# Slots named by 64 columns and six blocks, and places summed before they meet the limit

## The diff under test

A slot number within an expert (0 to 383) was split into a column of 128 and a third; it is now split into a column of 64 and one of six blocks. The one-hot `at_q` has 64 columns for each tile, and `send_names` makes two matmuls for each tile, one for each half of the output's partitions. `assign` no longer compares the place of every expert and class with a limit: it multiplies places with the candidates, sums them, and compares the sum with the token's own limit, which a new step `limits` computes after the first cut of a phase. The pair `w_out` is allocated in front of `w_in` rather than behind it, among the tensors that live through both stages. The diff:

```diff
--- before.py
+++ after.py
@@ -32,6 +32,7 @@
 TILES = N // PT
 KC = DM // 128
 CAP = N // E
+H1, H2 = F1 // 128, F2 // 128
 PICK = 2 * D + E
 WF = PAIRS * (PT + 1)
 PART = 1024
@@ -61,6 +62,7 @@
 
     def __init__(self, ctx, nc):
         self.raw = ctx.enter_context(nc.sbuf_tensor("raw", [128, 2, PART], F32))
+        self.w_out = [ctx.enter_context(nc.sbuf_tensor("w_out" + n, [128, H2, DM], F32R)) for n in ("_hi", "_lo")]
         self.w_in = [ctx.enter_context(nc.sbuf_tensor("w_in" + n, [128, KC * F2], F32R)) for n in ("_hi", "_lo")]
         self.loaded = [ctx.enter_context(nc.semaphore(f"loaded{i}")) for i in range(2)]
         self.split_hi = ctx.enter_context(nc.semaphore("split_hi"))
@@ -478,10 +480,12 @@
 
 
 J = 64
+Q = 64
+SIDES = PT // Q
+BLOCKS = CAP // Q
 ROUNDS = 5
 BIG = 1e38
 BASE = 4096
-H1, H2 = F1 // 128, F2 // 128
 MIDS = H1 + H2
 ET = CAP // PT
 WARM = 22
@@ -506,8 +510,8 @@
         self.one_to_J, self.rank = sb("one_to_J", [128, J]), sb("rank", [128, E])
         self.not_run = sb("not_run", [128, E])
         self.fill, self.limit = sb("fill", [128, E]), sb("limit", [128, E])
-        self.to_127, self.tile_no = sb("to_127", [128, 128], BF16), sb("tile_no", [128, TILES])
-        self.part_no, self.third_no = sb("part_no", [128, 1]), sb("third_no", [128, ET])
+        self.to_Q, self.tile_no = sb("to_Q", [128, Q], BF16), sb("tile_no", [128, TILES])
+        self.part_no, self.block_at = sb("part_no", [128, 1]), sb("block_at", [128, BLOCKS])
         self.open_logits, self.choice = sb("open_logits", [128, TILES, E]), sb("choice", [128, TILES, E], BF16)
         self.value, self.first = sb("value", [128, TILES]), sb("first", [128, TILES])
         self.low, self.steps = sb("low", [128, ROUNDS + 1]), sb("steps", [128, ROUNDS])
@@ -530,9 +534,9 @@
         pool.iota(self.not_run[:, :], [[-1, E]], base=E, channel_multiplier=0, **iota)
         pool.iota(self.fill[:, :], [[CAP, E]], base=BASE, channel_multiplier=0, **iota)
         pool.iota(self.limit[:, :], [[CAP, E]], base=BASE + CAP, channel_multiplier=0, **iota)
-        pool.iota(self.to_127[:, :], [[1, 128]], base=0, channel_multiplier=0, **iota)
+        pool.iota(self.to_Q[:, :], [[1, Q]], base=0, channel_multiplier=0, **iota)
         pool.iota(self.tile_no[:, :], [[1, CHUNKS], [CHUNKS, B]], base=0, channel_multiplier=0, **iota)
-        pool.iota(self.third_no[:, :], [[1, ET]], base=0, channel_multiplier=0, **iota)
+        pool.iota(self.block_at[:, :], [[Q, SIDES], [PT, ET]], base=0, channel_multiplier=0, **iota)
         pool.iota(self.part_no[:, :], [[0, 1]], base=0, channel_multiplier=1, **iota)
         pool.memset(self.ones[:, :], 1.0)
         pool.memset(self.full[:, :], 0.0)
@@ -577,7 +581,7 @@
 
 
         w_in = [x[:, :].rearrange("p (k f) -> p k f", k=KC) for x in weights.w_in]
-        w_out = pair("w_out", [128, H2, DM])
+        w_out = weights.w_out
         w1, w2 = pair("w1", [128, KC, F1]), pair("w2", [128, H1, DM])
         rows = sb("rows", [PT, ET, DM])
         xT, yT = pair("xT", [128, KC, CAP]), pair("yT", [128, KC, CAP])
@@ -591,7 +595,7 @@
         open_logits = tables.open_logits
         choice = tables.choice
         rank, one_to_J, not_run, fill, limit = tables.rank, tables.one_to_J, tables.not_run, tables.fill, tables.limit
-        to_127, tile_no, part_no, from_p, ones = tables.to_127, tables.tile_no, tables.part_no, tables.from_p, tables.ones
+        to_Q, tile_no, part_no, from_p, ones = tables.to_Q, tables.tile_no, tables.part_no, tables.from_p, tables.ones
         restart, shares, slot, waiting = tables.restart, tables.shares, tables.slot, tables.waiting
         bound, need, three, zeros = tables.bound, tables.need, tables.three, tables.zeros
         best = sb("best", [128, TILES])
@@ -602,17 +606,19 @@
         pick_base, expert = sb("pick_base", [128, 1]), sb("expert", [128, 1], I32)
         high, passed = sb("high", [128, 1]), sb("passed", [128, 1])
         cuts = sb("cuts", [128, J])
-        at_q = sb("at_q", [128, TILES, 128], BF16)
-        above = at_q[:, 0:TILES // 2, :].rearrange("p t (h j) -> p (t h) j", h=2)
+        at_q = sb("at_q", [128, TILES, Q], BF16)
+        assert J == Q
+        above = at_q
         full_of, full = sb("full_of", [J, E], BF16), tables.full
         rest = sb("rest", [J, E])
         sure, maybe = sb("sure", [128, TILES]), sb("maybe", [128, TILES])
         cand = sb("cand", ECT, BF16)
-        upto, place, got = sb("upto", ECT), sb("place", ECT), sb("got", ECT, BF16)
-        slot_i, slot_q, slot_t = sb("slot_i", [128, TILES], I32), sb("slot_q", [128, TILES], I32), sb("slot_t", [128, TILES], I32)
-        q_f, t_f = sb("q_f", [128, TILES]), sb("t_f", [128, TILES])
-        at_t = sb("at_t", [128, TILES, ET])
-        names = sb("names", [128, TILES, 2, ET], BF16)
+        upto, place = sb("upto", ECT), sb("place", ECT)
+        slot_i, slot_q = sb("slot_i", [128, TILES], I32), sb("slot_q", [128, TILES], I32)
+        q_f, block_f = sb("q_f", [128, TILES]), sb("block_f", [128, TILES])
+        at_block = sb("at_block", [128, TILES, BLOCKS])
+        names = sb("names", [128, TILES, 2, BLOCKS], BF16)
+        own_limit, held = sb("own_limit", [128, TILES]), sb("held", [128, TILES])
         ids_f, new_ids = sb("ids_f", [128, ET]), sb("new_ids", [128, ET])
 
         ps = ctx.enter_context(nc.psum_tensor("ps", [128, 8, 512], F32))
@@ -836,6 +842,11 @@
                                        first[:, :].unsqueeze(2).to_broadcast(TE), ALU.is_equal))
                 link(dve.tensor_tensor(value[:, :], best[:, :], waiting[:, :], ALU.min))
 
+            def limits(e):
+
+                link(dve.tensor_tensor(open_logits[:, :, :], choice[:, :, :], tile_wide(limit[:, :]), ALU.mult))
+                link(dve.tensor_reduce(own_limit[:, :], open_logits[:, :, :], AX.X, ALU.add))
+
             def cut(e, r):
 
                 link(dve.tensor_scalar(cuts[:, :], one_to_J[:, :], steps[:, r:r + 1], low[:, r:r + 1], ALU.mult, ALU.add))
@@ -872,9 +883,6 @@
                 dve.tensor_tensor(cand[:, :, 0, :], by_expert, sure[:, :].unsqueeze(1).to_broadcast(over_e), ALU.mult)
                 dve.tensor_tensor(cand[:, :, 1, :], by_expert, maybe[:, :].unsqueeze(1).to_broadcast(over_e),
                                   ALU.mult).then_inc(cand_ready, 1)
-
-            def ect(ap):
-                return ap.unsqueeze(2).to_broadcast([128, E, 2 * TILES])
 
             def flat(ap):
                 return ap[:, :, :, :].rearrange("p e c t -> p e (c t)")
@@ -899,11 +907,11 @@
             def assign(e):
 
                 link(dve.tensor_tensor(flat(place), flat(upto), W, ALU.add))
-                link(dve.tensor_tensor(flat(got), flat(place), ect(limit[:, :]), ALU.is_lt))
-                link(dve.tensor_tensor(flat(got), flat(got), flat(cand), ALU.mult))
-                link(dve.tensor_tensor(flat(place), flat(place), flat(got), ALU.mult))
+                link(dve.tensor_tensor(flat(place), flat(place), flat(cand), ALU.mult))
                 link(dve.tensor_reduce(slot_add[:, :], place[:, :, :, :].rearrange("p e c t -> p t (e c)"), AX.X, ALU.add))
-                link(dve.tensor_tensor(slot[:, :], slot[:, :], slot_add[:, :], ALU.add))
+                link(dve.tensor_tensor(held[:, :], slot_add[:, :], own_limit[:, :], ALU.is_lt))
+                link(dve.tensor_tensor(held[:, :], held[:, :], slot_add[:, :], ALU.mult))
+                link(dve.tensor_tensor(slot[:, :], slot[:, :], held[:, :], ALU.add))
 
             def update(e):
 
@@ -916,21 +924,20 @@
 
             def name(e):
 
-                over_t = [128, TILES, ET]
+                over_block = [128, TILES, BLOCKS]
                 link(dve.tensor_scalar(slot_i[:, :], slot[:, :], pick_base[:, 0:1], None, ALU.subtract))
-                link(dve.tensor_scalar(slot_q[:, :], slot_i[:, :], 127, None, ALU.bitwise_and))
-                link(dve.tensor_scalar(slot_t[:, :], slot_i[:, :], 7, None, ALU.logical_shift_right))
+                link(dve.tensor_scalar(slot_q[:, :], slot_i[:, :], Q - 1, None, ALU.bitwise_and))
                 link(dve.tensor_copy(q_f[:, :], slot_q[:, :]))
-                link(dve.tensor_copy(t_f[:, :], slot_t[:, :]))
-                link(dve.tensor_tensor(at_t[:, :, :], tables.third_no[:, :].unsqueeze(1).to_broadcast(over_t),
-                                       t_f[:, :].unsqueeze(2).to_broadcast(over_t), ALU.is_equal))
-                link(dve.tensor_tensor(names[:, :, 0, :], at_t[:, :, :], tile_no[:, :].unsqueeze(2).to_broadcast(over_t), ALU.mult))
-                link(dve.tensor_scalar(names[:, :, 1, :], at_t[:, :, :], part_no[:, 0:1], None, ALU.mult))
+                link(dve.scalar_tensor_tensor(block_f[:, :], slot[:, :], pick_base[:, 0:1], q_f[:, :], ALU.subtract, ALU.subtract))
+                link(dve.tensor_tensor(at_block[:, :, :], tables.block_at[:, :].unsqueeze(1).to_broadcast(over_block),
```

(15 more changed lines are left out.)

## What the kernel has to compute

```python
def _moe_ref(x, w_gate, w1, w2):            # x: 3072 x 384, the attention's output
    cap = N // E                             # 384 tokens for each of 8 experts
    logits = x @ w_gate
    flat = logits.flatten()
    for idx in np.argsort(-flat):            # all (token, expert) pairs, best first
        tok, e = (int(idx) // E, int(idx) % E)
        if assigned[tok] >= 0 or counts[e] >= cap:
            continue
        assigned[tok] = e
        counts[e] += 1
    for e in range(E):
        mask = assigned == e
        out[mask] = np.maximum(x[mask] @ w1[e], 0.0) @ w2[e]

def _moe2_ref(x, w_in, w_out):               # on every token again
    h = x @ w_in
    return (h * np.clip(h + 3.0, 0.0, 6.0) / 6.0) @ w_out
```

## Where the time went without the edit

| | |
|---|---|
| time, median of 3 runs | 847.43 us (847.37 to 847.79) |
| the profiled execution: its own time, its span | 846.4 us, 844.7 us |
| mean granted TensorE clock | 0.973 |
| PE busy | 791.2 us, 94% |
| PE weight loads busy | 754.6 us, 89% |
| VectorE busy | 590.7 us, 70% |
| ScalarE, GpSimd busy | 354.2 us, 290.9 us |
| PE busy from 160 to 170 us, from 300 to 380 us | 2.34 us, 80.00 us |
| PE waits for `at_q` in `send_names` | 11.5 us in 3 waits, the longest 9.8 us |

### One profiled run, no edit

How to read it: one execution, slowest core, us unless ns; L and a number is a source line. 1 busy time by engine, 2 the same in 40 slices (tenths; PEclk the granted TensorE clock), 3 DMA queues, 4 the chain that set the end, 5 groups by cost and what they waited for, 6 DMA issues and landing times.

```text
span 844.7 us, 17496 instructions
## 1 busy us (share of the span) xinstructions
PE 791.2 (94%) x6242; PEld 754.6 (89%) x6242; DVE 590.7 (70%) x1125; ACT 354.2 (42%) x783; POOL 290.9 (34%) x305
## 2 busy tenths in 40 slices
PE   5999999239999999999999999999999999999996
PEld 4999987128899999999999999999999999999996
DVE  7999998787688658756866676677667766873211
ACT  4888886014434333423352334234423432343332
POOL 4344442002455313611351245035403531362133
PEclk9999999559999999999999999999999999999998
DMA  8566661024223101300230032012201210131000
GB/s 303 204 239 229 232 236 62 19 79 154 71 76 103 53 0 50 121 35 0 74 102 28 0 107 88 9 50 72 83 0 50 88 67 0 50 102 54 1 1 29
DMA packets 22407, 70.15 MB, mean 83 GB/s; under 512 B 2912, under 2 KB 9312, under 8 KB 22368
## 3 DMA queue, kind: packets, MB, share of 16 engines
q1 hardware_dynamic: 19296, 60.18, 20.5%
q0 software_dynamic: 3072, 9.44, 3.4%
HBM read 60.17 MB, written 9.44 MB: 82 GB/s over the span
## 4 chain that ended last, share of the span: by engine, by line
PE 73%; DVE 6%; issue 1%; POOL 1%; DMA 0%; ACT 0%; POOLq 0%; DVEq 0%; ACTq 0%
PE ps L1082 24%; PE ps L1086 23%; PE ps L1083 23%; PE ps L1043 1%; DVE at_q L844 1%; PE ps L1074 1%; DVE at_q L933 1%; PE ps L1065 0%; DMA rows<-x_rows,gather_ids 0%; DVE got L902 0%; POOL out L744 0%; POOL act_lo L730 0%; POOL w_out_lo L708 0%; DVE slot_add L905 0%; DVE cuts L841 0%
## 5 line engine op out<-in xcount | busy, mean ns | idle before, releaser
L730 POOL TENSOR_TENSOR act_lo<-gate,act_hi 128x384 fp32r<-128x384 f32 x128 | 152.7, 1193 | 348.4 <-ACT act_hi L799 348.1
L794 ACT ACTIVATE gate<-ps,three 128x384 f32<-128x384 f32 x128 | 74.5, 582 | 229.3 <-PE ps L1086 184.6
L1000 DVE SCALAR_TENSOR_TENSOR gate<-gate,ps 128x384 f32<-128x384 f32 x128 | 70.5, 552 | 95.8 <-ACT gate L794 93.1
L1082 PE MATMUL ps<-yT_hi,w_in_hi 128*128 128x384 f32 x384 | 133.4, 347 | 0.8 <-DVE gate L1000 0.8
L1082 PE MATMUL ps<-w_out_hi,act_hi 128*128 128x384 f32 x384 | 129.8, 338 | 0.0
L1083 PE MATMUL ps<-yT_hi,w_in_lo 128*128 128x384 f32 x384 | 129.4, 337 | 0.0
L1083 PE MATMUL ps<-w_out_lo,act_hi 128*128 128x384 f32 x384 | 128.5, 335 | 0.0
L1086 PE MATMUL ps<-yT_lo,w_in_hi 128*128 128x384 f32 x384 | 88.5, 338 | 0.0
L1086 PE MATMUL ps<-w_out_hi,act_lo 128*128 128x384 f32 x384 | 88.2, 337 | 0.1
L780 ACT ACTIVATE act_hi<-ps 128x384 fp32r<-128x384 f32 x64 | 31.5, 492 | 134.1 <-PE ps L1086 133.1
L984 DVE SCALAR_TENSOR_TENSOR act_lo<-ps,act_hi 128x384 fp32r<-128x384 f32 x64 | 35.5, 555 | 72.6 <-ACT act_hi L780 72.6
(11 more groups left out here) (182 smaller groups left out, 1547.6 us busy)
## 6 DMA issues: line engine op xcount, KB each, us to landing
raw<-in_w SPq DMA_DIRECT2D x48, 512.0 KB, 3.3
attn_wrk<-in_wrk SPq DMA_DIRECT2D x24, 770.5 KB, 4.5
attn_v<-in_v SPq DMA_DIRECT2D x24, 192.0 KB, 4.5
x_rows<-attn_x SPq DMA_DIRECT2D x24, 192.0 KB, 1.9
raw<-in_w_in SPq DMA_DIRECT2D x6, 512.0 KB, 5.3
raw<-in_w_out SPq DMA_DIRECT2D x6, 512.0 KB, 3.7
rows<-x_rows,gather_ids POOLq DMA_INDIRECT x24, 3.1
out<-rows,scatter_ids POOLq DMA_INDIRECT x24, 2.6
```

The source lines that it names most:

```text
L730: pool.tensor_tensor(act[1][:, (H1 + g) % 3, :], gate[:, g % 2, :], act[0][:, (H1 + g) % 3, :].bitcast(F32), ALU.subtract).then_inc(g_lo, 1)
L794: act_.activation(gate[:, g % 2, :], mid[g % 2], ACT.Relu, bias=three[:, 0:1]).then_inc(gate_relu, 1)
L1000: dve.scalar_tensor_tensor(gate[:, g % 2, :], gate[:, g % 2, :], 6.0, mid[g % 2], ALU.min, ALU.mult).then_inc(gate_ready, 1)
L1082: pe.matmul(out_, weights_hi, data_hi, start=start, stop=False)
```

## Measured

New time over old: 1.0057, so slower.

The change makes the kernel slower: 852.76 us (851.21 to 853.17, 4 runs) against 847.40 us (846.14 to 847.79, 4 runs), ratio 1.0057 with a 95% interval of 1.0041 to 1.0074.

What follows compares the result with a forecast made beforehand. Before the first expert, VectorE's serial chain was taken to bound the kernel; after it, TensorE. Opening -1.9, first expert -1.0 and name steps +4.3 summed to +1.4 us, so 848.9 us, range 844.2 to 850.8.

Steps and rivals of the forecast that it cites:

- slower likelier than faster: Whole kernel: chances given were faster 0.33, within 0.2% 0.30, slower 0.37.
- The opening chain wins about 1.9 us: VectorE's routing and gather before the first expert: shorter one-hot and dropped assign operations outweigh added work, net about -1.9 us.
- The first computation of the limits: Opening chain on VectorE: about 0.8 us, 0.42 of it hidden in the wait for counts, so +0.4 us.
- The first expert gives back about 1.0 us, by the shorter one-hot: First expert: TensorE's short waits behind VectorE, 0.79 us on the gate and 0.5 on the one-hot, shrink by about 1.0.
- Each of the seven later name steps costs TensorE 0.62 us, 4.3 in all: send_names in seven phases: 24 to 48 load-and-matmul pairs, halved columns not halving a pair's cost, +4.3 us.
- 26 ns: send_names on TensorE: taken as the fixed cost of one load-and-matmul pair, from 24 pairs in 0.62 us.
- The strong rival: send_names: 26 ns is loading 128 columns, 64 take half, 48 pairs cost what 24 did; 844.6 us, no separate chance.
- After the first expert, VectorE's work is hidden; only TensorE's added instructions cost time: Expert phases: TensorE busy 80.00 of 80 us from 300 to 380 us, so VectorE's savings there are hidden.

## Looking back

### Why the prediction was wrong

The forecast was 848.9 us, range 844.2 to 850.8, slower likelier than faster. It came out slower, at 852.76 us, outside the range.

**Main cause: a late gate.** The expert stage, from the first expert matmul to TensorE's last group of nine, lost 7.0 us (641.09 to 648.06 us), and the largest part comes from the new step that computes each token's own limit. In the phases it was put between the first counting cut for the next expert and the phase's last gate operation, the VectorE step that TensorE's last w_out groups need. That gate came 1.34 us later in the phase that was read, 1.2 of it VectorE's own, and TensorE stood still for it once in each of seven phases. With that step moved one gate group earlier and nothing else changed, the expert stage took 644.23 us, 3.8 us less, and TensorE's waits for the activated gate were gone. The median of all runs fell by less, to 850.71 us, 2.1 us below the change; by medians alone this cause and the next one, at 2.0 us, are of one size.

**Second cause: where the tensors lie.** The changed kernel with an unused 128 bytes behind one table, and the old kernel with w_out moved alone, have the same addresses of the operands of the expert layers. Between these two the rest of the change costs the expert stage 644.58 - 639.62 = 5.0 us. The other 7.0 - 5.0 = 2.0 us are the layout's, if the two add up. The medians, each against the old kernel on its own chip, split their 5.4 us into 3.4 and 2.0 in the same way. The move of w_out by itself is not the culprit: alone it made the old kernel faster, 845.24 against 847.37 us. The change also made a table smaller, which shifts all later tensors by 128 bytes. Taking that shift back in the changed kernel won 3.5 us in the expert stage and brought the time to 848.23 us (852.80 for the change on the same chip), with steady groups of nine matmuls at 1561 (w_in) and 1573 ns (w_out) instead of 1589 and 1588. With w_out left in its place the same shift nearly cancels: 1568 and 1585 ns, against 1593 and 1561 before.

Point by point:

- *The opening chain wins about 1.9 us.* Right, though the terms given for it add up to 1.7. From the first counting matmul to the first expert matmul it went from 41.46 to 39.23 us, 2.2 less. The one-hot takes 1.83 instead of 3.42 us. The first computation of the limits cost about 0.3 us beyond the idle time it filled, where 0.4 was forecast.
- *The first expert gives back about 1.0 us, by the shorter one-hot.* The size was nearly right, the reason half. Both of TensorE's waits behind VectorE in the first expert, 0.8 us for a gate and 0.5 for the one-hot, are gone. With the names changed alone only the second went, and with w_out moved alone neither did, so the first goes to what is left of the change, `assign` and `limits`. At equal layout the first expert, with the added pairs and the late gate in it, became 0.8 us shorter.
- *Each of the seven later name steps costs TensorE 0.62 us, 4.3 in all.* The mechanism was half right and the size too high. Doubling the pairs added 0.25 us where they stand (618 to 864 ns), and the last fp32 matmul in front of them hands over 0.09 us later (268 instead of 178 ns). That makes 0.34 us, 2.3 in seven phases. 26 ns was the cost of a tile's load and matmul, not of any pair: the loads of a tile's two halves start 3 to 13 ns apart, and the pair of pairs costs 32 ns. With the names changed alone the kernel took 848.08 against 847.37 us. The strong rival, 48 pairs at the price of 24, was wrong as well. The 2.0 us too many in this term hid part of what was missing: with 2.3 in its place the forecast would have been 846.8 us, 5.9 below the measured time. That it leaned to slower was luck to that extent.
- *After the first expert, VectorE's work is hidden; only TensorE's added instructions cost time.* This is the step that failed. The window of 300 to 380 us in which TensorE was busy throughout shows that nothing waits now. It does not show how much later the last gate of a phase may come. The limits step in the phases, in front of that gate, had no term in the sum, and cost 3.8 us of the expert stage.
- *The allocation had no term either.* The prediction took equal instructions to cost the same at any address. It cost 2.0 us.

The sum with the measured terms: -2.2 (opening), +3.8 (late gate), +2.3 (pairs), +2.0 (layout), and -1.1 left over, which is mostly the first expert's two waits that are gone (-1.3). That gives +4.8 us, the difference of the profiled spans; the medians differ by 5.4.

The Trainium skill, TensorE: Matmul & The Clock Gate, section "Weight-path perf modes — Fast Weight Load (FWL) and DoubleRow", says that the fast weight load needs the full 128 columns and a type other than FP32. The trace agrees in direction: the bf16 load of 64 columns took 113 ns, that of 128 columns 96 ns. The same page, section "Step-by-step: what each phase is for", gives TensorE separate read ports for weights and for the streamed operand. No run here shows the ports; what the runs show is that nine equal matmuls took from 1560 to 1593 ns, by the offsets of their operands.

### What to carry to other kernels

An engine with 30% idle time, as VectorE here, still has deadlines. Before a step is added to it, look for the operation behind the step that another engine waits for, and read how late it may come. Put the step right behind the data that it needs, in a group with slack.

A smaller or moved tensor moves all those behind it. Before the time is put down to the instructions, repeat the run with a pad that restores the old addresses, and compare one steady group of matmuls in both traces.

### What was not expected of the hardware

The pace of equal fp32 matmuls, 128x384 against 128x128 weights, depended in these kernels on where the operands start in SBUF. Offsets of the high halves in bytes and medians in ns for nine matmuls:

| kernel | w_in, yT | w_in pace | w_out, act | w_out pace |
|---|---|---|---|---|
| before | 25984, 191136 | 1593 | 79008, 200352 | 1561 |
| the change (profiled twice); the same with the limits step a group earlier | 75136, 191008 | 1589 | 25984, 200224 | 1588 (1587 once) |
| w_out moved alone; the change with 128 bytes | 75136, 191136 | 1561 | 25984, 200352 | 1573 |
| the change with two pads of 32 bytes around the weight pairs | 75168, 191072 | 1581 | 26016, 200288 | 1560 |
| before, with the names of 64 columns alone | 25984, 191008 | 1568 | 78880, 200224 | 1585 |

Equal addresses gave equal paces, within 1 ns, in different programs. The layers with w1 and w2, which also moved, stayed at 1560 and 1565 ns in every run. What it is in the addresses stays open. It is not the place modulo 64: w_out and act both lay 32 past a multiple of 64 before and with the names alone, at 1561 and 1585 ns. It is not the distance between the two operands alone either: 121344 bytes in the same two cases.
